# A fourth place for v in a fused attention and two-layer expert kernel, with its own load semaphores

### Which function is being tuned?

```python
def phi(x):
    proj = np.einsum('bhsd,df->bhsf', x, w_phi)
    proj = proj - np.max(np.abs(proj), axis=-1, keepdims=True)
    return np.concatenate([np.exp(proj), np.exp(-proj)], axis=-1)
q_p, k_p = (phi(q), phi(k))
kv = np.einsum('bhsf,bhsd->bhfd', k_p, v)
z = np.sum(k_p, axis=2)
x = (q_p @ kv) / (q_p @ z + 1e-06)          # then tokens x (heads * 64)
# an expert layer, twice: e_idx = argmax of the router's logits
for e in range(E):
    mask = e_idx == e
    h = np.maximum(x[mask] @ w1[e], 0.0)
    out[mask] = gate_w[mask, None] * (h @ w2[e])   # the second layer has one more gate
```

### Which lines change?

v gets `NV = 4` places, each with a semaphore of its own (`s_vin`); k and q stay with three places and `s_load`, which now counts their eight transfers a pair. `load(i)` waits for the key sums of pair i - 4, the pair whose place of v it takes, in place of pair i - 3; its wait for the transposes of q stays. `transpose_k` waits for k and q, `gather_kv` for v. The first place of v lies ahead of the unused stretch, which is shorter by 672 elements.

```diff
--- before.py
+++ after.py
@@ -25,7 +25,8 @@
 VW = DH + 1
 XW = VW + E
 NW = 74
-ROOM = 6144
+ROOM = 5472
+NV = 4
 BANK = 512
 WSET = 2 * DC * F
 PIECE = 2048
@@ -188,6 +189,7 @@
             mq = sb("mq", [P, 8], c=a)
             mt = sb("mt", [P, 2], c=a)
             kp = sb("kp", [P, 2, CT, 2 * FEAT], c=a)
+            vs = [sb("vs0", [P, 10, VW], c=a)]
             sb("apart", [P, ROOM], c=a)
             kvc = sb("kvc", [P, 2 * P], c=a)
             kvt = sb("kvt", [P, 2 * FEAT], c=a)
@@ -203,7 +205,7 @@
             qs = [sb(f"qs{n}", [P, 8, DH], c=a) for n in range(3)]
             ks = [sb(f"ks{n}", [P, 8, DH], c=a) for n in range(3)]
             tl = [sb(f"tl{n}", [P, 2, DH], c=a) for n in range(3)]
-            vs = [sb(f"vs{n}", [P, 10, VW], c=a) for n in range(3)]
+            vs += [sb(f"vs{n}", [P, 10, VW], c=a) for n in range(1, NV)]
 
 
         taken[0] = before_wts
@@ -240,6 +242,7 @@
         s_const, s_const1, s_wphi = sem("s_const"), sem("s_const1"), sem("s_wphi")
         s_wg, s_misc, s_k0, s_q0, s_warm = (sem(n) for n in ("s_wg", "s_misc", "s_k0", "s_q0", "s_warm"))
         s_load = [sem(f"s_load{n}") for n in range(3)]
+        s_vin = [sem(f"s_vin{n}") for n in range(NV)]
         s_xst = [sem(f"s_xst{n}") for n in range(NXO)]
         s_raw = [sem(f"s_raw{n}") for n in range(PPS)]
         s_first = [sem(f"s_first{n}") for n in range(PPS)]
@@ -312,7 +315,11 @@
 
         def loaded(i):
 
-            return 16 * (12 * (i // 3 + 1) - (8 if i % 3 == 0 else 0))
+            return 16 * 8 * (i // 3 + (i % 3 > 0))
+
+        def loaded_v(i):
+
+            return 16 * 4 * (i // NV + 1)
 
         def last_ones(n):
 
@@ -343,13 +350,14 @@
                 r = i % 3
                 if i >= 3:
                     eng.wait_ge(s_tq, i - 2)
-                    eng.wait_ge(s_kv, i - 2)
+                if i >= NV:
+                    eng.wait_ge(s_kv, i - NV + 1)
                 for src, dst in ((k, ks), (q, qs), (v, vs)):
                     s_ = src[b, h:h + 2]
                     main = s_[:, 0:MAIN * P, :].rearrange("h (p c) d -> p h c d", p=P)
                     order = "p (h c) d -> p h c d" if dst is vs else "p (c h) d -> p h c d"
-                    d_ = dst[r][:, 0:8, 0:DH].rearrange(order, h=2)
-                    done = s_load[r] if i or dst is vs else s_k0 if dst is ks else s_q0
+                    d_ = dst[i % NV if dst is vs else r][:, 0:8, 0:DH].rearrange(order, h=2)
+                    done = s_vin[i % NV] if dst is vs else s_load[r] if i else s_k0 if dst is ks else s_q0
                     for h_ in range(2):
                         eng.dma_start(d_[:, h_, :, :], main[:, h_]).then_inc(done, 16)
                     if i == 0 and dst is qs:
@@ -357,9 +365,9 @@
                             eng.dma_start(wphi[half * DH:(half + 1) * DH, :], w_phi).then_inc(s_wphi, 16)
                 for src, dst in ((k, ks), (q, qs), (v, vs)) if i else ((v, vs),):
                     for t in range(2):
-                        tail = vs[r][:, 8 + t, 0:DH] if dst is vs else tl[r][:, 0 if dst is ks else 1, :]
+                        tail = vs[i % NV][:, 8 + t, 0:DH] if dst is vs else tl[r][:, 0 if dst is ks else 1, :]
                         eng.dma_start(tail[t * TAIL:(t + 1) * TAIL, :], src[b, h + t, MAIN * P:S, :]
-                                      ).then_inc(s_load[r], 16)
+                                      ).then_inc(s_vin[i % NV] if dst is vs else s_load[r], 16)
 
             def store_x(i):
 
@@ -432,7 +440,7 @@
         @block.gpsimd
         def _(eng):
             eng.memset(kvs[:, :, :, :], 0.0)
-            for r in range(3):
+            for r in range(NV):
                 eng.memset(vs[r][:, 0:8, DH:VW], 1.0)
             eng.memset(wgd[:, :, :, :], 0.0)
             eng.memset(oh1[:, CT, :], 0.0)
@@ -1557,8 +1565,8 @@
 
             def gather_kv(i):
 
-                r = i % 3
-                eng.wait_ge(s_load[r], loaded(i))
+                v_of = vs[i % NV]
+                eng.wait_ge(s_vin[i % NV], loaded_v(i))
                 if i:
                     eng.wait_ge(s_kvg, i)
                 else:
@@ -1569,8 +1577,8 @@
                     for g in range(2):
                         n = 2 * h + g
                         for c in range(CT):
-                            k_, v_ = (kp[:, h, c], vs[r][:, 4 * h + c, :]) if c < MAIN else (
-                                kp[:, 0, MAIN], vs[r][:, 8 + h, :])
+                            k_, v_ = (kp[:, h, c], v_of[:, 4 * h + c, :]) if c < MAIN else (
+                                kp[:, 0, MAIN], v_of[:, 8 + h, :])
                             for a in range(2):
                                 at = g * FEAT + HALF * a
                                 last = eng.matmul(p_k[HALF * a:HALF * (a + 1), n * VW:(n + 1) * VW],
```

### What does the profiler show before the change?

How to read it: one execution, slowest core, us unless ns; L and a number is a source line. 1 busy time by engine, 2 the same in 40 slices (tenths; PEclk the granted TensorE clock), 3 DMA queues, 4 the chain that set the end, 5 groups by cost and what they waited for, 6 DMA issues and landing times. The chain is left out here.

```text
span 1453.7 us, 37555 instructions
## 1 busy us (share of the span) xinstructions
PE 1405.5 (97%) x12174; PEld 1204.5 (83%) x12174; DVE 699.1 (48%) x1360; ACT 527.0 (36%) x922; POOL 402.0 (28%) x477
## 2 busy tenths in 40 slices
PE   6999999998999999999999999789999999999997
PEld 6999989888788888888888888668888888888886
DVE  3676667665855233253433244556223454344352
ACT  4666666665332121141321123413112233223231
POOL 1102211213542232242332233443222222222221
PEclk9999999999999999999999999889999999999999
DMA  5444444447444121133421122443211442343211
GB/s 128 107 116 101 102 114 114 106 115 219 129 175 152 38 42 41 38 89 95 135 61 40 38 40 91 97 147 117 88 45 42 154 160 94 102 153 102 95 44 35
DMA packets 180879, 141.81 MB, mean 98 GB/s; under 512 B 131147, under 2 KB 149963, under 8 KB 180176
## 3 DMA queue, kind: packets, MB, share of 16 engines
q1 hardware_dynamic: 156976, 92.43, 21.9%
q0 software_dynamic: 19936, 46.42, 11.3%
q10 hardware_dynamic: 3776, 0.33, 0.2%
HBM read 105.92 MB, written 32.67 MB: 95 GB/s over the span
## 5 line engine op out<-in xcount | busy, mean ns | idle before, releaser
L1714 PE MATMUL bank<-wts,hh 128*128 (+1 forms) x1280 | 327.2, 398 | 1.3 <-ACT hh L856 1.0
L1714 PEld LDWEIGHTS bank<-wts,hh 128*128 128x128 f32 x1280 | 235.7, 189 | 47.8 <-issue 1.8
L1697 PE MATMUL bank<-wts,xh 128*128 (+1 forms) x640 | 257.8, 403 | 9.7 <-issue 7.4
L1699 PE MATMUL bank<-wts,xl 128*128 (+1 forms) x640 | 251.8, 393 | 0.0
L1698 PE MATMUL bank<-wts,xh 128*128 (+1 forms) x640 | 250.8, 392 | 0.0
L856 ACT ACTIVATE hh<-bank 128x512 fp32r<-128x512 f32 x160 | 87.0, 595 | 445.6 <-PE bank L1744 445.6
L1343 DVE TENSOR_SCALAR ys<-bank,pair 128x512 f32<-128x512 f32 x80 | 60.0, 751 | 282.7 <-PE bank L1714 282.7
L1714 PE MATMUL bank<-wts,hl 128*128 (+1 forms) x640 | 172.6, 392 | 0.0
L1697 PEld LDWEIGHTS bank<-wts,xh 128*128 128x128 f32 x640 | 120.8, 189 | 34.5 <-issue 11.5
L1333 DVE TENSOR_SCALAR hid<-bank 128x512 f32<-128x512 f32 x80 | 55.2, 689 | 194.5 <-PE bank L1699 193.9
L1714 PEld LDWEIGHTS bank<-wts,hl 128*128 128x128 f32 x640 | 120.7, 189 | 26.6
(11 more groups left out here) (266 smaller groups left out, 2067.0 us busy)
## 6 DMA issues: line engine op xcount, KB each, us to landing
raw<-in_moe_w SPq DMA_DIRECT2D x52, 1024.0 KB, 7.6
ks<-in_k SPq DMA_DIRECT2D x64, 128.0 KB, 3.1
qs<-in_q SPq DMA_DIRECT2D x64, 128.0 KB, 3.9
vs<-in_v SPq DMA_DIRECT2D x64, 128.0 KB
x_tokens<-xo SPq DMA_DIRECT2D x32, 256.0 KB, 3.3
wts<-raw POOLq DMA_DIRECT2D x4, 1024.0 KB, 7.3
xin<-x_tokens,pair POOLq DMA_INDIRECT x86, 4.6
bins<-pair,idx POOLq DMA_INDIRECT x83, 3.9
```

The source lines that it names most:

```text
L1697: eng.matmul(dst[:, :], xh[:, c, :], wh, start=c == 0, stop=False)
L1699: last = eng.matmul(dst[:, :], xl[:, c, :], wh, start=False, stop=c == DC - 1)
L1714: last = eng.matmul(b_y[:, :], h_[:, c, :], wts[:, bass.ds(p_, 1), s_, at:at + D], start=c + m + s_ == 0, stop=c + m == FC)
```

### What were the times without the change?

| | |
|---|---|
| median of 3 runs | 1452.84 us (1451.01 to 1453.71) |
| the profiled execution's own time | 1455.86 us |
| its span | 1453.7 us |
| mean granted TensorE clock | 0.987 |
| TensorE busy | 1405.5 us (97%) |
| VectorE busy | 699.1 us (48%) |
| ScalarE busy | 527.0 us (36%) |
| GpSimd busy | 402.0 us (28%) |

### What was predicted before the run?

The prediction took TensorE to bound attention, idle mainly in waits for loads. It summed 5.7 us of waits, 1.3 us at pair 1 and 2 us of clock to 9 us, less 1 us at the handover: 1445 us, range 1440 to 1451 us.

### Faster or slower?

The edit hardly moved the run time (-0.39%).

| | before | after |
|---|---|---|
| median | 1453.45 us (1450.62 to 1458.77, 20 runs) | 1449.02 us (1440.81 to 1451.48, 20 runs) |
| the profiled execution's own time | 1455.86 us | 1450.30 us |
| its span | 1453.7 us | 1448.5 us |
| first expert matmul starts | 380.84 us | 376.49 us |

The ratio is 0.9961 with a 95% interval of [0.9948, 0.9974]: 0.39% faster, about 5.7 us. That is also the difference of the means (1453.63 and 1447.97 us); the medians lie 4.4 us apart. In the profiled executions the gain came from the attention stage: of the 5.2 us between the spans, 4.35 us are there when the first expert matmul starts.

The account below looks back on a forecast made before the run.

Parts of the forecast that it names:

- the 9 us that were added up for the end of attention: Attention stage: 5.7 us of covered waits, 1.3 us at pair 1 and 2 us of clock, summed to 9 us.
- the long wait and the clock: Where the expert weights join: TensorE's 3.72 us wait would be covered, and the held clock would return 2 us.
- TensorE bounds the attention stage: Attention: TensorE idles for little more than six `transpose_k` waits that ended with a v load, 9.4 us in all.
- The permission comes a pair sooner: SyncE's loads: permitted about 10.4 us sooner; lead grows about 1 us a pair, near 10 us when expert weights join.
- the 9.3 us of issuing a pair: SyncE's queue: twelve loads and two stores a pair take about 9.3 us to issue when nothing stretches them.
- The lead covers the waits: Late attention: a 10 us lead covers the 3.72 us wait and those of 1.1, 0.5 and 0.3 us: 5.7 us.
- the rival of the prediction: Weight loads meet more pair loads, wait and low clock merely move, handover waits for VectorE: near 1454 us; no separate chance.
- The split semaphores save 1.3 us at pair 1: Pair 1: `transpose_k` no longer counts v, saving the 1.3 us issue of two v tails from a 3.45 us wait.
- Without the wait the clock holds: Around the long wait: full clock instead of 0.83 returns about 3 us, of which 2 us were counted.
- 1 us is lost at the handover to the experts: Attention to experts: 1 us taken off the gain for the handover, where VectorE is 90% busy.

### Why was the prediction right in direction and range, and too large in size?

The kernel was forecast at 1445 us, range 1440 to 1451, about 8 us faster. It took 1449.02 us, a ratio of 0.9961 [0.9948, 0.9974], 5.7 us faster by the ratio and 4.4 us by the medians. **The main cause of the gain is that the transposes of k no longer wait for loads through most of the attention stage: four waits of 0.2 to 1.1 us and 1.3 us at pair 1 are gone, the k transposes of pair 29 start 4.9 us sooner, and expert work starts 4.35 us sooner in the profiled executions. The main cause of the shortfall is that SyncE cannot use the earlier permission: it is issuing all the time, its lead is gone when the first expert's weights join the traffic, and a wait of TensorE moves by a pair there in place of going away. From the k transposes of pair 29 to the first expert matmul it took 52.4 us before and 52.9 us after, and 45.9 and 46.2 us in two kernels without that wait, one with fewer issues a pair and one with little weight traffic.**

That the time lies in the forecast range owes something to the range's width and to luck. Of the 9 us that were added up for the end of attention, 5.7 us (the long wait and the clock) did not come; what is left of the sum is 3.3 us, and the profiled executions show 4.35 us there. And the small waits that were put to the earlier permission also go without it.

- *TensorE bounds the attention stage, and its idle time is the waits of the k transposes for v loads, 9.4 us in six.* Right in the main. In a kernel with every such wait after pair 1 gone (two tails a transfer, below) expert work began at 366.77 us in place of 380.84 us, 14.1 us sooner. The waits removed are 7.3 us of that, the low clock behind the long one about 2.5 us (estimated from the 5 us that TensorE was busy at half rate), two waits for copies by ScalarE 1.6 us, and an earlier full rate at the first pairs 1.2 us; some 1.5 us are in no wait that the records name.
- *The permission comes a pair sooner, the lead grows by 1 us a pair and is near 10 us at the weights.* **This step failed.** Against the time at which the old kernel was permitted to load (the key sums of pair j-3), the lead was 5.3 us at pair 11, 2.3 us at pair 29 and nothing at pair 30. TensorE took 10.9 us for a pair without a wait and not 10.4 us, which would have left SyncE even more slack; but the 9.3 us of issuing a pair was the undisturbed case. Stretched transfers made it 11.1 us on average from pair 11 to 29, against TensorE's 11.0 us, so there was no slack to gather. What stretches them in that part was not tried. With the two tails of k in one transfer and those of q in another, ten issues a pair for the same bytes, the lead was 10.9 us and the kernel took 1441.19 us, a ratio of 0.9901 [0.988, 0.9923]. With ten issues and the old permission it took 1449.58 us, 0.9946 [0.9924, 0.9967], and waited 3.9 us at pair 31. So the earlier permission is worth something once SyncE has time. With twelve issues and the split semaphores, the kernels with and without it (0.9961 and 0.9971) can't be told apart.
- *The lead covers the waits of 3.72, 1.1, 0.5 and 0.3 us: 5.7 us.* (They add up to 5.6 us; a sixth wait of 0.2 us was left out.) The small ones went. The long one, at pair 30, was replaced at pair 31 by 1.36 us of idle time that no record explains and a wait of 2.29 us for the q tail: 3.65 us. This is the rival of the prediction, that wait and low clock merely move, and it happened for this part alone. When the four weight transfers were cut to a sixteenth, the wait at pair 31 was 4.28 us (1447.76 us in all); when GpSimd's copies of the weights were cut too, it was gone, and the kernel took 1442.98 us, 0.9905 [0.989, 0.992]. Two remedies, a real lead or little traffic, each end it.
- *The split semaphores save 1.3 us at pair 1.* Right, with 1.27 us: the k transposes there started at 16.66 us in place of 17.93 us. But the split did more. With the old permission put back and the semaphores kept, the k transposes of pair 29 started at 323.80 us, as good as the whole change's 323.55 us (328.47 us before); the kernel took 1450.74 us, 0.9971 [0.9954, 0.9987], and no k transpose waited between pairs 2 and 29; in the prediction all these waits were put to the lead. With the permission kept and k waiting for v again it took 1446.52 us, 0.9939 [0.9917, 0.9961], none waited there either, and pair 29 started at 325.34 us. Either half removes the small waits. By the times it stays open which is worth more, as the intervals overlap; up to pair 29 the profiled executions show nearly the whole gain with the semaphores alone.
- *Without the wait the clock holds, 2 us.* Half right. The clock fell to half (1.2 GHz of 2.4) when TensorE waited for loads beside the weights' traffic, before the change at pair 30 and after it at pair 31, and the 20 us from 340 us had a granted clock of 0.83 in both. As the wait did not go, nothing came back. In the two kernels without the wait the same 20 us had 1.00.
- *1 us is lost at the handover to the experts.* Not seen: from the first expert matmul to the end of the span it took 1072.9 us before, 1072.0 us after and 1072.7 us with ten issues a pair.

The runs fit this: the changed kernel spreads over 10.7 us (1440.81 to 1451.48), the two kernels without the last wait over 1.3 and 2.5 us (six runs each). That its fastest runs are those that miss the wait is argued, not shown, since only one execution has a trace, and its 1450.30 us is above the median. The mean granted clocks point that way: 0.991 to 0.993 in the five runs under 1445 us, 0.987 to 0.991 in the other fifteen.

The Trainium skill, "Perfetto Trace Analysis", section What "DMA-bound" means, lists as one way of being bound by transfers that the track of the issuing engine is solid with them. The trace agrees: between 100 and 210 us SyncE's issues filled 104.6 of 110 us before and 106.2 of 110 us after, and 90.1 us with ten issues a pair. The Trainium skill, "DMA: Bandwidth & Descriptors", section Issuing engines are not separate DMA queues, says that transfers started by SyncE, ScalarE and GpSimd share the same engines and interleave, and that starting them from several saves only the time of starting them. The runs agree that they meet: with SyncE's weight loads cut to a sixteenth the wait for a q tail still ended over 6 us after SyncE had issued it, and with GpSimd's copies cut too there was no wait.

### What carries over to other kernels?

Where an issuing queue seldom waits for its permission (6.6 us in eight times here), an earlier permission can't give it a long lead. So first compare the queue's issue time a round, stretched transfers included, with the round of the engine that it feeds (11.1 and 11.0 us here). Where they are equal, shorten the issuing as well, for instance by merging transfers: with merged transfers the ratio was 0.9946 under the old permission and 0.9901 under the earlier one, both with the split semaphores. Semaphores that count only what the waiting instruction reads took away the small waits by themselves. And where a stretch of heavy traffic follows, ask for the lead at that place, not for the average.

### What did the runs show of the hardware?

- The undisturbed issues on SyncE's queue took about the same time whatever they moved: 0.63 us for 128 KB of k, 0.62 us for a tail of 16 KB, 0.55 us for two tails in one of 32 KB, 0.4 us for 1 MB of weights. Beside the weights' traffic some were stretched: two q transfers took 6.22 us after the change, where 1.30 us was usual.
- An idle time of 3.7 us on TensorE cost more than itself: the clock was at half from about 342 us until past 348 us, and of that TensorE was busy for some 5 us, which is 2.5 us of work lost by the half rate.
- Idle times on TensorE with no releaser in the records, 1.36 us after the change and 1.89 us with ten issues and the old permission, came while the share of busy DMA engines was near 1. What TensorE waits for there was not tried.
